# Recurrence, dense layer and routed experts on one core: another order of the first stage, and the gate product in three parts

**Profile.** The page is one execution under the profiler, slowest core; times in us unless marked ns, Lnnn a source line. Parts: engine busy times, 40 slices in busy tenths (PEclk is TensorE's granted clock), DMA queues, the critical chain, the costliest instruction groups (busy, mean ns, idle before and its releaser), DMA issues.

```text
span 1015.0 us, 23195 instructions
## 1 busy us (share of the span) xinstructions
PE 972.4 (96%) x9468; PEld 590.8 (58%) x9468; DVE 489.8 (48%) x1245; ACT 456.5 (45%) x1078; POOL 284.7 (28%) x282
## 2 busy tenths in 40 slices
PE   5779999999999999999999999997999999999996
PEld 4646656565556556565655565454565665665653
DVE  6665454455455445544554531346556556555200
ACT  4566557657566666666566644600111211211220
POOL 1155233343343335333433410002021121121311
PEclk9789999999999999999999999998999999999998
DMA  6761211211211211121111000003144044043400
GB/s 203 207 193 31 60 30 40 73 31 33 66 45 31 61 53 31 30 66 48 31 59 37 30 8 30 0 9 129 43 165 148 26 170 149 24 172 146 173 24 23
DMA packets 51338, 74.39 MB, mean 73 GB/s; under 512 B 27041, under 2 KB 45601, under 8 KB 48801
## 3 DMA queue, kind: packets, MB, share of 16 engines
q1 hardware_dynamic: 43504, 31.91, 11.2%
q0 software_dynamic: 5376, 34.61, 9.2%
q10 hardware_dynamic: 2352, 6.40, 1.9%
HBM read 58.73 MB, written 9.44 MB: 67 GB/s over the span
## 4 chain that ended last, share of the span: by engine, by line
PE 90%; DVE 4%; DMA 1%; ACT 1%; SPq 1%; issue 1%; POOL 0%; POOLq 0%; ACTq 0%; DVEq 0%
PE banks L1499 24%; PE banks L1514 23%; PE banks L1647 12%; PE banks L1657 10%; PE banks L1426 3%; PE banks L1546 3%; PE banks L1601 2%; PE banks L1446 2%; DVE work L1181 2%; PE banks L1421 2%; PE banks L1463 2%; PE banks L1670 2%; PE banks L1404 2%; PE banks L1391 1%; PE banks L1636 1%
## 5 line engine op out<-in xcount | busy, mean ns | idle before, releaser
L1499 PE MATMUL banks<-xT,wi 128*128 128x384 f32 x768 | 274.1, 495 | 2.5 <-DVE g L1036 1.4
L1514 PE MATMUL banks<-wo,g 128*128 128x392 f32 x672 | 245.4, 501 | 0.0
L728 POOL TENSOR_TENSOR work<-work 128x384 f32<-128x384 f32 x112 | 130.8, 1188 | 243.2 <-ACT work L644 232.3
L1499 PEld LDWEIGHTS banks<-xT,wi 128*128 128x128 f32 x768 | 140.4, 190 | 96.2 <-DVE work L1036 5.9
L1514 PEld LDWEIGHTS banks<-wo,g 128*128 128x128 f32 x672 | 121.2, 190 | 74.0
L841 ACT ACTIVATE sp<-banks 128x384 f32<-128x384 f32 x128 | 62.7, 490 | 202.1 <-PE banks L1499 202.1
L1647 PE MATMUL banks<-work 128*128 128x384 f32 x384 | 143.4, 507 | 0.4 <-ACT work L943 0.2
L1036 DVE SCALAR_TENSOR_TENSOR g<-banks,sp 128x384 f32<-128x384 f32 x112 | 62.0, 554 | 144.9 <-ACT sp L845 144.9
L734 POOL TENSOR_TENSOR work<-work 128x384 f32<-128x384 f32 x84 | 85.5, 1033 | 128.8 <-ACT work L651 128.8
L1657 PE MATMUL banks<-work 128*128 128x384 f32 x336 | 120.3, 495 | 0.0
L950 ACT ACTIVATE work<-banks 128x384 f32<-128x384 f32 x64 | 31.4, 490 | 170.8 <-PE banks L1647 170.8
(11 more groups left out here) (178 smaller groups left out, 986.9 us busy)
## 6 DMA issues: line engine op xcount, KB each, us to landing
work<-in_f SPq DMA_DIRECT2D x64, 72.0 KB, 2.1
work<-in_k SPq DMA_DIRECT2D x64, 72.0 KB, 2.0
work<-in_q SPq DMA_DIRECT2D x64, 72.0 KB, 2.0
work<-in_v SPq DMA_DIRECT2D x32, 144.0 KB, 2.2
x_rows<-x2s SPq DMA_DIRECT2D x7, 576.0 KB, 3.3
xT<-work SPq DMA_DIRECT2D x94, 36.0 KB, 1.9
work<-in_w_outT ACTq DMA_DIRECT2D x3, 1024.0 KB, 6.4
wi<-in_w_in ACTq DMA_DIRECT2D x1, 1536.0 KB, 8.6
```

Source lines behind the costliest of these rows:

```text
L728: ops.tensor_tensor(dst[rows, z, :], src[rows, s, :], expo[rows, (7 * u + e) % EXPO, :], ALU.mult).then_inc(done, 1)
L1499: last = nc.tensor.matmul(h_ps[:, n % 2, 0:TOK], wi[:, kk, ft * P:(ft + 1) * P], xT[:, t % 2, kk, :], start=(kk == 0), stop=(kk == KT - 1))
L1514: last = nc.tensor.matmul(x2_ps[:, m, 0:OW], g[:, n % 4, m * P:(m + 1) * P], wo[:, ft, :], start=(ft == 0), stop=(ft == FT - 1))
```

**Timings so far.**

| | before |
|---|---|
| median of three runs | 1016.4 us (1014.43 to 1018.05) |
| the profiled execution | 1016.77 us, span 1015.0 us |
| mean granted TensorE clock | 0.978 of full |
| busy, PE / DVE / ACT / POOL | 96% / 48% / 45% / 28% |
| chain that ended last, PE share | 90% |

**Task.**

```python
# recurrence: q, k, v, f_logit are (4, 8, 768, 48)
f = 1.0 / (1.0 + np.exp(-f_logit))
for t in range(S):
    state = f[:, :, t, :, None] * state + np.einsum('bhd,bhe->bhde', k[:, :, t], v[:, :, t])
    y[:, :, t] = np.einsum('bhd,bhde->bhe', q[:, :, t], state)
x = np.ascontiguousarray(y.transpose(0, 2, 1, 3)).reshape(B * S, H * D)      # 3072 x 384
# dense layer: w_in (384, 2048), w_out (2048, 384)
h = x @ w_in
x = (np.maximum(h, 0.0) + np.log1p(np.exp(-np.abs(h)))) @ w_out
# experts: w_gate (384, 8), w1 (8, 384, 1024), w2 (8, 1024, 384), cap = 3072 // 8
logits = x @ w_gate
# the largest free (token, expert) pair is taken first, up to cap tokens for each expert
for e in range(E):
    out[assigned == e] = np.maximum(x[assigned == e] @ w1[e], 0.0) @ w2[e]
```

**Change tried.** The first list of the change is TensorE's: the gate product is split by blocks of 128 of its inner dimension into gate0, gate1 and gate2, of four matmuls each, which stand before Y2, before S3 and before Y3; KV3 comes ahead of S3. VectorE scans KV3 ahead of S3 and copies the gate product ahead of R44 and R15. ScalarE takes KV3 ahead of X24. In SyncE's program the load of f for unit 3 moves from behind the loads of v2 to just behind those of f2. Each half of w_in is loaded in three transfers in place of one; the three of the first half stand apart in ScalarE's list, and the woT transfers come later in it. Each woT transfer has a semaphore of its own.

```diff
--- before.py
+++ after.py
@@ -112,18 +112,18 @@
 
 TENSOR_EARLY = order("""
     F0 Da0 Db0 F1 T0 Dc0 KV0 Da1 F2 Db1 S0 Dc1 F3 Da2 Y0 T1 Db2 KV1 T2 Dc2 S1 Da3 Y1 Db3 KV2 Dc3 S2
-    Y2 T3 S3 KV3 Y3 gate0""")
+    gate0 Y2 T3 KV3 gate1 S3 gate2 Y3""")
 
 
 
 SCALAR_EARLY = order("""
-    log0 Xa0 Xb0 T0 log1 Xc0 wi0 Xa1 KV0 Xb1 log2 Xc1 woT0 Xa2 Y0 T1 KV1 woT1 Xb2 log3 Xc2 log4 woT2 T2 Xa3
-    Y1 KV2 wo0 Xb3 Xc3 Y2 T3 X24 log5 KV3 X34 X44 Y3 X25 X35""")
+    log0 Xa0 Xb0 T0 log1 Xc0 wi0 Xa1 KV0 Xb1 log2 Xc1 wi1 Xa2 Y0 T1 KV1 woT0 Xb2 log3 Xc2 log4 woT1 T2 Xa3
+    Y1 wi2 KV2 Xb3 Xc3 woT2 wo0 Y2 T3 KV3 X24 log5 X34 X44 Y3 X25 X35""")
 
 
 VECTOR_EARLY = order("""
     tri0 lim0 Wa0 lim1 Wb0 Wc0 Wa1 lim2 KV0 S0 Wb1 lim3 Wc1 start0 lim4 Wa2 KV1 Wb2 S1 R14 Wc2 Wa3 R24 KV2
-    S2 Wb3 Wc3 lim5 R34 S3 R44 KV3 R15 gate0 R25 R35""")
+    S2 Wb3 Wc3 lim5 R34 KV3 S3 gate0 R44 R15 R25 R35""")
 
 
 
@@ -364,7 +364,8 @@
         s_ident = sem("s_ident")
         s_masks = sem("s_masks")
         s_con = sem("s_con")
-        s_woT = sem("s_woT")
+        s_woT = [sem(f"s_woT{i}") for i in range(KT)]
+        s_wg = sem("s_wg")
         s_wi = [sem(f"s_wi{i}") for i in range(2)]
         s_wo = [sem(f"s_wo{i}") for i in range(2)]
         s_f = [sem(f"s_f{i}") for i in range(3)]
@@ -455,9 +456,9 @@
                 engine.dma_start(into[:, r], stage[row:row + n, u % 2, r, :].rearrange("p (j n) -> p j n", n=CK)
                                  ).then_inc(s_x[t % 2][p], 16)
 
-        def load_wi(engine, h):
+        def load_wi(engine, h, kk):
             fs = slice(h * F1 // 2, (h + 1) * F1 // 2)
-            engine.dma_start(wi[:, :, fs], w_in.rearrange("(k p) f -> p k f", p=P)[:, :, fs]).then_inc(s_wi[h], 16)
+            engine.dma_start(wi[:, kk, fs], w_in.rearrange("(k p) f -> p k f", p=P)[:, kk, fs]).then_inc(s_wi[h], 16)
 
         def load_wo(engine, h):
             ts = slice(h * FT // 2, (h + 1) * FT // 2)
@@ -522,6 +523,7 @@
             load_f(1)
             load_v(0)
             load_f(2)
+            load_f(3)
             load_kq(1)
             for r in range(2):
                 sp_.dma_start(leafmask[64 * r:64 * r + CK, :],
@@ -531,11 +533,10 @@
             load_v(1)
             load_kq(2)
             load_v(2)
-            load_f(3)
             load_kq(3)
             load_f(4)
             sp_.wait_ge(s_wgpad, 1)
-            sp_.dma_start(wg[:, :, 0:E], w_gate.rearrange("(k p) e -> p k e", p=P)).then_inc(s_woT, 16)
+            sp_.dma_start(wg[:, :, 0:E], w_gate.rearrange("(k p) e -> p k e", p=P)).then_inc(s_wg, 16)
             load_v(3)
             load_kq(4)
             store_features(0)
@@ -550,7 +551,8 @@
             store_features(3)
             load_v(6)
             load_f(7)
-            load_wi(nc.sync, 1)
+            for kk in range(KT):
+                load_wi(nc.sync, 1, kk)
             load_wo(nc.sync, 1)
             sp_.dma_start(con[:, :], cst[:, ROUTE0:]).then_inc(s_con, 16)
             load_kq(7)
@@ -896,9 +898,9 @@
                         act.wait_ge(s_yev, 2 * PAIRS)
                         features_out(act, u, 1)
                 elif name == "wi":
-                    load_wi(nc.scalar, 0)
+                    load_wi(nc.scalar, 0, u)
                 elif name == "woT":
-                    act.dma_start(woT[:, u, :], w_outT.rearrange("(k p) f -> p k f", p=P)[:, u, :]).then_inc(s_woT, 16)
+                    act.dma_start(woT[:, u, :], w_outT.rearrange("(k p) f -> p k f", p=P)[:, u, :]).then_inc(s_woT[u], 16)
                 elif name == "wo":
                     load_wo(nc.scalar, 0)
                 elif name == "log":
@@ -1466,17 +1468,19 @@
                             if (j, hd) == (TT - 1, 1):
                                 last.then_inc(s_Y, 1)
 
-            def gate_product():
-
-
-                pe.wait_ge(s_woT, 16 * (KT + 1))
-                pe.wait_ge(s_exp, 7 * (PAIRS - 1) + 3)
+            def gate_product(kk):
+
+
+                pe.wait_ge(s_woT[kk], 16)
+                if kk == 0:
+                    pe.wait_ge(s_wg, 16)
+                    pe.wait_ge(s_exp, 7 * (PAIRS - 1) + 3)
                 wide = F1 // QUARTERS
-                for kk in range(KT):
-                    for j in range(QUARTERS):
-                        last = nc.tensor.matmul(x2_ps[j * QC:(j + 1) * QC, 0, 0:wide], wg[:, kk, :],
-                                                woT[:, kk, j * wide:(j + 1) * wide], start=(kk == 0), stop=(kk == KT - 1))
-                last.then_inc(s_gate, 1)
+                for j in range(QUARTERS):
+                    last = nc.tensor.matmul(x2_ps[j * QC:(j + 1) * QC, 0, 0:wide], wg[:, kk, :],
+                                            woT[:, kk, j * wide:(j + 1) * wide], start=(kk == 0), stop=(kk == KT - 1))
+                if kk == KT - 1:
+                    last.then_inc(s_gate, 1)
 
             def gate_back():
                 pe.wait_ge(s_gateT, 1)
@@ -1489,7 +1493,7 @@
                 if n == 0:
                     pe.wait_ge(s_dec, PAIRS)
                 if ft in (0, FT // 2) and t == 0:
-                    pe.wait_ge(s_wi[ft // (FT // 2)], 16)
+                    pe.wait_ge(s_wi[ft // (FT // 2)], 16 * KT)
                 if ft == 0:
                     for p in range(PAIRS):
                         pe.wait_ge(s_x[t % 2][p], 32 * len(feature_rows(p)) * (t // 2 + 1))
@@ -1562,7 +1566,7 @@
                     from_states(u)
                     from_chunks(u)
                 elif name == "gate":
-                    gate_product()
+                    gate_product(u)
                 else:
                     differences(u, name)
             for n in range(LAST):
```

**Forecast.** PE is the limit behind the first 70 us, so the start's gain should last: 4.1 + 2 + 1.4 = 7.5 us less, 1009.0; with some lost to later loads, 1009.5 us, range 1006 to 1013.

**Outcome.**

| | before | after |
|---|---|---|
| median of five runs | 1017.95 us (1014.43 to 1018.29) | 1012.38 us (1011.26 to 1013.87) |
| span of the profiled execution | 1015.0 us | 1010.4 us |
| mean granted TensorE clock | 0.978 | 0.978 |

The forecast was 1009.5 us, or 6.9 us less than the 1016.4 us measured then. The measured time lies in the range given; the gain is about two thirds of the forecast one.

What follows compares the result with a forecast made beforehand.

Steps and rivals of the forecast that it cites:

- The step on the cause of the stall: At the logits of unit 3: PE stands still 4.08 us for f, issued late; issued behind f2, 4.1 us less.
- The first terms: Up to the last early output: 4.1 us from the f wait, 2 us from the clock, about zero before Y3.
- The step on the gate product: Behind Y3: moving the 3.76 us gate product gives nothing directly, but frees VectorE, for which ScalarE idled: 1.4 us.
- the danger: Before the first dense block: a pause of almost 4 us drops the clock, costing 4 to 5 us; slower 0.03.

**Why the prediction was wrong in size, and right in direction.**

**The cause of the gain is the loads, and the weight transfers above all.** The kernel before with the change's loads alone, and its order of the engines otherwise untouched, took 0.9941 of the time of before (0.9925 to 0.9958); the full change took 0.9956 (0.9937 to 0.9976). The prediction named one load, that of f for unit 3. With that one alone moved the ratio was 0.9985 (0.9975 to 0.9994), only 1.5 us. The first and the last of these kernels differ in the weight transfers alone, and their intervals do not touch.

**The step on the cause of the stall failed.** The prediction said that TensorE stands still for 4.08 us because a load is issued late, and that issuing it earlier gives this back; it counted no gain for the order of the weight transfers. With only the early load, the turn of the logits of unit 3 began at 17.82 us in place of 22.89, and then VectorE stood 5.12 us for the next load of f, issued at 18.59 us and awaited until 27.30. What both waits had in common was that the transfer engines were full: one transfer of 1.5 MB of w_in and 1 MB transfers of w_outT ran beside the small loads, at a DMA share of 1.06 between 16 and 23 us before and of 1.04 between 23 and 28 us with the early load alone. With 0.5 MB pieces of w_in spread over the stage and w_outT issued at 23.09 us in place of 18.88, the share was 0.76, and VectorE's wait for that load 1.50 us. With everything of the change but the early load of f, no engine waited for a load of f in the execution profiled, in which TensorE turned those logits only at 21.75 us, held by a pause of its own, and the ratio was 0.9965 (0.9946 to 0.9984), with runs from 1010.91 to 1016.91 us: so whether the early load is needed at all is not shown. Nor does a run here take the splitting of w_in apart from the later issue of w_outT and of w_out; which of them relieves the loads stays open.

The Trainium skill says in "DMA: Bandwidth & Descriptors", section "Issuing engines are not separate DMA queues", that transfers started by different engines run on the same 16 DMA engines and interleave. The traces agree: ScalarE issued the weights and SyncE the load of f, and its second half, issued at 15.94 us, still needed 6.90 us in the chain of waits, against a median of 2.1 us over the kernel.

**The first terms came out as a sum, but not one by one.** The prediction had 4.1 us for the wait, 2 us for the clock behind it and about zero for the scan of the last unit's states (KV3) against the gate parts, 6.1 us by the output of the last early unit. The trace after shows that output 5.68 us earlier, and that is in part luck: 4.84 us were there already when the logits of unit 3 were turned, and only 0.84 us came between there and the output. The clock between 23 and 34 us rose from 0.58 to 1.00, as expected once TensorE did not pause; but between 34 and 46 us it was 0.63, where it had been 0.99 before. The gate product, counted as three parts of 1.25 us, took 1.50, 1.93 and 1.93 us there.

**The step on the gate product failed.** The prediction said that moving it out of the travel time of the features gives nothing directly, and added 1.4 us for ScalarE, which would no longer wait. The 1.4 us came: between the second dense block and the first projection 1.84 us were gained, and the wait of 1.38 us ahead of the third block is gone, which the kernels with the gate product behind the last output all show (1.38 to 1.44 us). But 3.38 us were lost ahead of them:

- 2.14 us by the clock. Before, the gate product kept TensorE busy while the features travelled; the clock, 0.50 up to 58 us, was 0.64 from 58 to 60 us and 1.00 from 60 us on, so it was back at full when the first dense block began at 61.19. After, TensorE idled 4.92 us there and worked the block at half clock, in 4.18 us instead of 2.17. With the same gate product done a second time in that gap, and thrown away, the block began at the same 56.74 us, took 2.17 us, and the first projection came 2.08 us earlier.
- 1.24 us by the order of VectorE and ScalarE. The copy of the gate product now stands ahead of a difference (R44) that ScalarE needs before it evicts the last output. With R44 ahead of the copy the eviction began at 51.77 us instead of 53.32, and the first dense block 5.49 us behind the last output instead of 6.88 (5.64 before). The ratio, 0.9955, does not resolve this.

So from the output of the last early unit to the first projection the change gave -1.84 + 2.14 + 1.24 = 1.54 us back, where the prediction expected to gain 1.4. The prediction's sum was 7.5 us (which leaves 1008.9 us, not the 1009.0 written) and 4.14 us were there at the first projection: of the 3.36 us between them 2.94 lie here, and 0.42 in the first terms (6.1 against 5.68). With the three gate parts put back together behind the last output, the first projection came 0.35 us earlier than after the change, and the ratio was 0.9944 (0.9925 to 0.9964), against 0.9956 with them apart: the split itself is worth nothing that can be measured.

The prediction did name the clock as the danger, but as a fall from full speed behind a new pause. The traces show something else: in the executions profiled the clock was at half well ahead of the gap, in both kernels, from 46 us before and from about 38 us after. What the gate product did before was to raise it in time. (With R44 ahead of the copy, and the same order on TensorE, the clock was 1.00 from 38 to 50 us and fell only then; the first block took 4.18 us there too.) The Trainium skill, "TensorE: Matmul & The Clock Gate", section "Part 1: The HAM clock gate", says that "the default state is throttled, and activity releases the throttle". The stretches with the gate product repeated in the gap agree: 0.50 from 52 to 54 us, 0.76 from 54 to 56 us while it ran, 1.00 from 56 us on.

What stays open, beside the weights: what KV3 ahead of the scores is worth. The kernel with the change's loads, KV3 early and the gate product whole behind the last output took 0.9944 of the time of before, and the one with the loads alone 0.9941. The first had its last early output 3.28 us and its first projection 1.43 us earlier in the trace, each read from a single execution, and the times show none of it.

**What to carry to other kernels.**

When an engine waits for a small load, look at what the transfer engines were carrying before moving that load: if they are full of weights that are needed much later, an earlier issue can merely hand the wait to the next load, and it is the large transfers that have to be cut, spread or put later. Before work is moved out of a gap in which TensorE waits for something else, read the granted clock on either side of the gap: work that seems to be hidden there may be what brings the clock up for the stage behind it. And when a copy is moved up in an in-order engine, look at what now stands behind it and who waits for that.

**What the runs showed of the hardware.**

Twelve matmuls whose result nobody reads, put ahead of the first dense block, made that block faster. They took 4.11 us in a gap of 4.92 us in which the granted clock had stood at 0.50 (1.2 GHz); the block of three matmuls behind them then took 2.17 us instead of 4.18, and nothing was delayed, since the block began at 56.74 us in both. And a load of f, two transfers of 72 KB for which the kernel's median from issue to landing is 2.1 us, was awaited 8.71 us from the start of its issue (18.59 to 27.30 us) with 1.5 MB of w_in (issued at 12.08 us) and 1 MB of w_outT (17.96 us) of another issuer ahead of it.
